# GpSimd and ScalarE share the weighted one-hots; the last two output steps run tile by tile; three weight loads move two steps later

## The edit

There are three edits. (1) The `oh_a` products of quarters 0 and 2 stay on GpSimd; quarters 1 and 3 are made on ScalarE, one activation per 42-column tile, ahead of its eight `w_hi` copies in program order. TensorE runs 1 instead of 4 filler matmuls between quarters, and VectorE's second square of the state rows moves from behind quarter 0 to behind quarter 3. (2) In the last group TensorE adds step 10 to tiles 4 and 5 first, then steps 10 and 11 to each of tiles 0 to 3, then step 11 to tiles 4 and 5. (3) While group 0's output steps run, the weight loads for group 1 are issued behind the `ost` loads of steps 5, 7 and 9 instead of 3, 5 and 7.

```diff
--- before.py
+++ after.py
@@ -271,7 +271,7 @@
         strow_s = sem("strow_s")
         rt = sem("rt")
         rt_a = sem("rt_a")
-        oh_a_s = sem("oh_a_s")
+        oh_a_s, oh_act = sem("oh_a_s"), sem("oh_act")
         rt_p = sem("rt_p")
         raw_s = [[sem(f"raw_s{a}{i}") for i in range(HC)] for a in range(2)]
         raw1_s = [sem(f"raw1_s{i}") for i in range(HC)]
@@ -551,8 +551,9 @@
                         load_o(g, j - (NF - NOST))
                 for j in range(NOST, NF):
                     load_o(g, j)
-                    if j in (NOST, NOST + 2, NOST + 4) and g + 1 < NGR:
-                        load_w(g + 1, (j - NOST) // 2)
+                    late = 2 if g == 0 else 0
+                    if j in (NOST + late, NOST + late + 2, NOST + late + 4) and g + 1 < NGR:
+                        load_w(g + 1, (j - NOST - late) // 2)
 
 
         @block.gpsimd
@@ -632,7 +633,7 @@
             batches(pool, step)
 
 
-            for k in range(4):
+            for k in (0, 2):
                 q = slice(QT[k], QT[k + 1])
                 pool.wait_ge(rt, RT_POS + (2 * k + 1))
                 pool.tensor_tensor(oh_a[:, q, :], oh_f[:, q, :], bc(tokrow[:, q], MT + 1),
@@ -896,6 +897,12 @@
             for k in range(NST):
                 act.wait_ge(stl_ps, NST + k + 1)
                 act.activation(strow[:, k, :], bank[k][:, :], ACT.Copy).then_inc(stl_sb, 1)
+
+            for k in (1, 3):
+                act.wait_ge(rt, RT_POS + (2 * k + 1))
+                for t in range(QT[k], QT[k + 1]):
+                    ins = act.activation(oh_a[:, t, :], oh_f[:, t, :], ACT.Copy, scale=tokrow[:, t:t + 1])
+                ins.then_inc(oh_act, 1)
 
             for i in range(NI):
                 act.wait_ge(xrow_s[i], 16 * B)
@@ -1257,11 +1264,11 @@
 
             for k in range(4):
                 pe.wait_ge(rt, RT_POS + (2 * k + 2))
-                pe.wait_ge(oh_a_s, k + 1)
+                pe.wait_ge((oh_a_s, oh_act)[k % 2], k // 2 + 1)
                 for t in range(QT[k], QT[k + 1]):
                     m = mm(bank[2][:, 0:MT + 1], oh_b[:, t, :], oh_a[:, t, :], t == 0, t == NT - 1)
                 if k < 3:
-                    keep_warm(4, bank[3], ident)
+                    keep_warm(1, bank[3], ident)
             m.then_inc(rt_p, 1)
             keep_warm(17, bank[3], ident)
 
@@ -1394,16 +1401,27 @@
                     pe.wait_ge(g2_s, unit(g, NF - 2) + 1)
                     pe.wait_ge(sg1_s, unit(g, NF - 1) + 1)
                     pe.wait_ge(u2_s, unit(g, NF - 1) + 1)
-                pe.wait_ge(hl_s, q + 1)
-                pe.wait_ge(ost_s[q % NOST], 16 * (q // NOST + 1))
-                for i in range(2 * n):
+                def add(i, j, done):
+                    q = ostep(g, j)
+                    pe.wait_ge(hl_s, q + 1)
+                    pe.wait_ge(ost_s[q % NOST], 16 * (q // NOST + 1))
                     for h_, w_ in ((ht_hi, 0), (ht_hi, 1), (ht_lo, 0)):
                         m = mm(bank[i][:, :], h_[:, q % 2, i // n, i % n * P:(i % n + 1) * P], ost[q % NOST][:, w_, :],
                                j == 0 and h_ is ht_hi and w_ == 0, j == NF - 1 and h_ is ht_lo)
-                    if j == NF - 1:
-                        m.then_inc(fin, 1)
-                    elif i == 2 * n - 1:
-                        m.then_inc(acc, 1)
+                    if done is not None:
+                        m.then_inc(done, 1)
+
+                if g < NGR - 1 or j < NF - 2:
+                    for i in range(2 * n):
+                        add(i, j, fin if j == NF - 1 else acc if i == 2 * n - 1 else None)
+                elif j == NF - 2:
+                    for i in range(2 * n - 2, 2 * n):
+                        add(i, j, None)
+                    for i in range(2 * n - 2):
+                        add(i, j, acc if i == 2 * n - 3 else None)
+                        add(i, j + 1, fin)
+                    for i in range(2 * n - 2, 2 * n):
+                        add(i, j + 1, fin)
 
             for g in range(NGR):
                 for j in range(NF):
@@ -1597,8 +1615,7 @@
                                       ALU.is_equal), False)
                 did(dve.tensor_tensor(oh_b[:, q, :], rows(io_b[:, :], n),
                                       bc(pi_b[:, q], P), ALU.is_equal), False)
-                if k == 0:
-                    square_state(1)
+            square_state(1)
 
             did(dve.tensor_tensor(te_cmp[:, :, :], bc(io_a[0:1, 0:MT], E - 1), rows(e8["cum"][0:1, 0:E - 1], MT),
                                   ALU.is_ge))
```

## What the kernel has to compute

```python
a = softmax(scale * x @ state.T);  xread = a @ state      # per batch, head
a2 = softmax(scale * state @ x.T); sread = a2 @ x
x = concat([xread, sread]) as rows of 512                 # 8 * (512 + 32) rows
expert_idx = argmax(cosine(x, expert_emb) / tau)          # 8 experts
for e in range(8):
    h = maximum(x[mask_e] @ w1[e], 0)                     # 512 -> 1024
    y[mask_e] = gate_w[mask_e] * (h @ w2[e])              # 1024 -> 512
g = y @ w_gate; val = y @ w_val                           # 512 -> 1536
out = (g * sigmoid(g) * val) @ w_out                      # 1536 -> 512
```

## Baseline

| what | value |
| --- | --- |
| median of three runs | 1451.49 us (1449.69 to 1452.12) |
| profiled execution: time, span | 1453.25 us, 1451.7 us |
| PE, PEld, DVE, ACT, POOL busy | 98%, 88%, 50%, 37%, 24% |
| chain that ended last | PE 91%, DMA 3%, DVE 2%, others 1% or less |
| eight `w_hi` copies of expert 1 on ScalarE (L905), first start to last end | 157.20 to 172.47 us |
| table load, square root, table load (L909, L912) | 1.28, 0.23, 1.28 us |
| exponential of the gate (L912) | 179.32 to 179.75 us |
| four `oh_a` products on GpSimd (L638), first start to last end | 162.66 to 171.72 us |
| last quarter's one-hots on VectorE (L1596, L1598) | end 169.97 and 171.10 us |
| first `xs_hi` (ACT), first `xs_lo` (DVE), first expert matmul (PE) | start at 182.11, 182.74, 183.57 us |
| one matmul of an output step, six tiles' step | 0.39 us, 4.08 us |
| last output matmul ends | 1440.9 us |

### One profiled run, no edit

One profiled execution on the slowest core, in us unless ns is written; L12 is line 12 of the kernel. 1 busy time (PEld: TensorE's weight loads), 2 busy tenths in 40 slices (PEclk: granted clock), 3 DMA queues, 4 the chain that ended last, 5 costly groups with the idle time before them and its releaser, 6 DMA issues.

```text
span 1451.7 us, 24872 instructions
## 1 busy us (share of the span) xinstructions
PE 1418.8 (98%) x7950; PEld 1280.1 (88%) x7951; DVE 724.6 (50%) x1335; ACT 530.5 (37%) x940; POOL 345.6 (24%) x426
## 2 busy tenths in 40 slices
PE   8999999999999999989999999999999999999996
PEld 8888878888888888879889989998999899989985
DVE  3777744336576453435545544544454445435531
ACT  5665422225365353333333233223323332243222
POOL 3333233232323433331024004300520061000001
PEclk9999899999999999999999999999999999999999
DMA  5663696346596574249768564847584668456723
GB/s 124 167 176 100 225 187 168 127 149 217 194 340 210 200 272 165 106 159 357 296 218 298 196 254 167 297 154 282 174 314 165 217 231 306 158 189 238 291 73 102
DMA packets 119369, 299.91 MB, mean 207 GB/s; under 512 B 53960, under 2 KB 65736, under 8 KB 110032
## 3 DMA queue, kind: packets, MB, share of 16 engines
q1 hardware_dynamic: 94432, 223.16, 45.2%
q0 software_dynamic: 19488, 65.59, 13.5%
q10 hardware_dynamic: 5328, 9.70, 2.2%
HBM read 240.70 MB, written 57.71 MB: 206 GB/s over the span
## 4 chain that ended last, share of the span: by engine, by line
PE 91%; DMA 3%; DVE 2%; ACT 1%; issue 1%; POOL 1%; SPq 1%; ACTq 0%; DVEq 0%; POOLq 0%
PE banks L1068 51%; PE banks L1364 34%; PE banks L1286 2%; PE banks L1275 1%; PE banks L1131 1%; DMA x_in<-in_x 1%; PE banks L1339 1%; DMA wst<-wsp 1%; SPq L421 1%; DMA ost<-osp 1%; PE banks L1115 0%; PE banks L1169 0%; ACT w_hi L932 0%; POOL out L764 0%; PE banks L1189 0%
## 5 line engine op out<-in xcount | busy, mean ns | idle before, releaser
L1364 PE MATMUL banks<-xo_hi,wst 128*128 128x384 f32 (+1 forms) x2016 | 490.1, 327 | 4.0 <-DVE xo_lo L1745 3.7
L1364 PEld LDWEIGHTS banks<-xo_hi,wst 128*128 128x128 f32 x2016 | 357.5, 189 | 5.2 <-issue 4.0
L1364 PE MATMUL banks<-xo_lo,wst 128*128 128x384 f32 (+1 forms) x1008 | 328.9, 326 | 0.0
L1068 PE MATMUL banks<-ost,ht_hi 128*128 128x512 f32 x816 | 252.9, 391 | 3.1 <-DMA ost<-osp 3.1
L1364 PEld LDWEIGHTS banks<-xo_lo,wst 128*128 128x128 f32 x1008 | 190.5, 189 | 0.2
L1068 PEld LDWEIGHTS banks<-ost,ht_hi 128*128 128x128 f32 x816 | 151.8, 188 | 34.2 <-issue 3.9
L764 POOL DMA_INDIRECT out<-orow,tok_c x34 | 33.6, 988 | 617.6 <-ACT orow L1015 611.5
L1068 PE MATMUL banks<-ost,ht_lo 128*128 128x512 f32 x408 | 159.0, 390 | 0.0
L1762 DVE TENSOR_TENSOR ht_lo<-hall,ht_hi 128x768 fp32r<-128x768 f32 (+1 forms) x72 | 65.8, 914 | 141.5 <-ACT ht_hi L1032 141.3
L1032 ACT ACTIVATE ht_hi<-hall 128x768 fp32r<-128x768 f32 (+1 forms) x72 | 58.2, 808 | 166.0 <-PE banks L1068 166.0
L1068 PE MATMUL banks<-w_hi,hid_hi 128*128 (+1 forms) x296 | 115.4, 390 | 0.0
(11 more groups left out here) (217 smaller groups left out, 2136.8 us busy)
## 6 DMA issues: line engine op xcount, KB each, us to landing
wst<-wsp SPq DMA_DIRECT2D x72, 1792.0 KB, 7.7
ost<-osp SPq DMA_DIRECT2D x72, 512.0 KB, 4.3
raw_a<-in_moe_w SPq DMA_DIRECT2D x48, 256.0 KB, 5.5
raw_b<-in_moe_w SPq DMA_DIRECT2D x48, 256.0 KB, 6.5
wsp<-pre_h POOLq DMA_DIRECT2D x24, 448.0 KB
wsp<-pre POOLq DMA_DIRECT2D x24, 448.0 KB, 4.0
ys<-yrow ACTq DMA_DIRECT2D x37, 256.0 KB, 3.3
x_in<-in_x SPq DMA_DIRECT2D x64, 128.0 KB, 3.0
```

Source lines behind the costliest of these rows:

```text
L1068: return pe.matmul(o, lhs, rhs, start=start, stop=stop)
L1364: m = pe.matmul(bank[s0 + to][:, 0:n], wst[c % 3][:, kt, h, wop, :], x_[:, xop_, kt, 0:n], start=start and kt == 0 and h == 0 and x_ is xo_hi,
```

## Expected

TensorE was taken to bound the kernel, so only its waits and the two ends could give time. Front +2.7, loads -2.4 and end -1.9 summed to -1.6 us, so 1449.9 us, range 1446.4 to 1453.6.

## On the chip

Change in run time: +0.16%.

The changed kernel takes 1454.68 us (median of fourteen runs) against 1452.9 us for the kernel before in the same comparison: a ratio of 1.0016, 95% interval 1.0009 to 1.0023. At 1452.9 us that is 2.3 us more (1.3 to 3.3), where 1.6 us less was forecast, and the time lies above the stated range. The ratio and its interval compare fast runs alone; three of the 28 runs (1574, 2027 and 3652 us) were slow ones, and so the ratio is not just that of the two medians.

What follows compares the result with a forecast made beforehand.

Steps and rivals of the forecast that it cites:

- the front: One-hot stage up to the first expert tile: later first xs_hi plus a chance of low clock, losing about 2.7 us.
- the load step: Group 0's output steps: weight loads two steps later give steps 6 and 8 slack, step 10 may wait a little; -2.4 us.
- a way to be slower: Strongest slower case: ScalarE's order 2 us, low clock 4, load waits only moved to steps 9 and 10; 1455.5 us.
- The start of the first tile: Front: first xs_hi starts near 183.2 instead of 182.11 us, behind ScalarE's copies and the gate work; +1.1 us.
- ScalarE's copies: Front: eight w_hi copies start only after ScalarE's last quarter (about 170.5), 1.06 us each, ending near 179 instead of 172.47.
- The half clock: First tile: after a wait of some 5 us its matmuls may run at half rate, up to +3.5 us; +1.6 taken.
- the first rows would be turned 3 us earlier: Front: TensorE turns the first rows about 3 us earlier, then waits some 5 us for ScalarE.
- The end: Last group: tiles finished every 1.36 us, first 2 us earlier; last scatter starts near 1443.4 instead of 1445.26; -1.9 us.
- its largest chance: Whole kernel: time within 0.2% of the kernel before, chance 0.50; faster by over 0.2% had 0.36, slower 0.14.

## Review

### Why the prediction was wrong: the later loads gave nothing, and they were to pay for the front

**The step that failed is the load step.** It said that weight loads issued two output steps later would leave the `ost` loads slack and take 2.4 us of 3.1 us of waits away. In the changed kernel the waits are 3.7 us, and the stretch from group 0's first output matmul to group 1's first product is 0.8 us longer (39.8 against 39.0 us). With this edit alone it was 40.2 us; six kernels that leave the loads as they were took 38.5 to 40.3 us, 39.2 on average, and the two with the edit 40.0, so again +0.8, though within the scatter. The time ratio of the edit alone was 1.0006 (0.9991 to 1.0022). That is 3.2 us off, of the 3.9 us between the forecast of -1.6 and the measured +2.3. The forecast had named this as a way to be slower, the waits only moving to steps 9 and 10, and gave "slower" a chance of 0.14 (its terms for that case add up to 1455.6 us, not the 1455.5 given).

**Why it failed.** The forecast looked at the two waits and not at the queue of bytes behind them. From the first weight load's issue to the start of the step whose `ost` load stands behind the last weight load, 24.6 us passed in the kernel before (712.39 to 737.03 us) and 24.6 us in the changed one (719.11 to 743.74). TensorE's work in that time is seven output steps and, in the old place, three turns of transposes of 0.9 us, in the new place two: 21.6 and 21.0 us without the waits. The burst itself has three weight loads of 1,792 KB and five `ost` loads of 512 KB, and one more `ost` load goes out right ahead of it: 8.7 MB, 21.6 us at the 400 GB/s that the DMA engines moved there. A load of 512 KB lands 4.3 us after its issue (median), some 3 us more than its bytes take at that rate; by this estimate the last one is there after 24.6 us. So the burst takes longer than the work beside it wherever it stands, and in the new place it stood beside less work. DMA was full for 22 us either way, from 714 to 736 us before and from 720 to 742 after, and TensorE waited at step 10 (2.50 us) and less at 6 and 8 (0.40 and 0.77 instead of 1.76 and 1.33). Moving a burst doesn't make it smaller.

What makes these steps wait was shown by taking the weight loads out from among the `ost` loads: with all three behind the last `ost` load, no wait for `ost` was left, the stretch fell to 35.4 us and the kernel took 0.9976 (0.9967 to 0.9986) of the time before. With the loads four steps apart one wait of 1.77 us stayed and the stretch was 37.4 us: there DMA had run down to 102 GB/s before the burst, but the `ost` load stood behind a weight load, and the matmul that needed it started 10.4 us after that weight load's issue. The Trainium skill, in "DMA: Bandwidth & Descriptors", section "Queues, rings and completion order", says that each DMA engine takes the descriptors of a ring in order; this wait agrees with it.

**The front was forecast well in size, less well in cause.** The front is the stretch from the first one-hot product (`oh_f`) to the transposes with which TensorE begins the second expert tile. The forecast was +2.7 us; the two traces show +2.0, and the whole one-hot edit alone showed +3.3 (32.2 against 28.9 us). Averaged, these two kernels take 31.5 us and five with the old code 29.0, so +2.5. By time the one-hot edit alone was 1.0009 (0.9996 to 1.0021), which is compatible with that and does not show it. The start of the first tile was put 1.1 us later and came 0.5 us later. ScalarE's copies stood behind its share of the one-hots as foreseen, but its eight copies took 7.7 us and not 8.5; its copy of the first turned rows came only 0.1 us later than before, and the other 0.4 us passed because VectorE finished its work on the gate first. The half clock was given 1.6 us, as a chance; it came in both traces of the whole edit, and the stretch from the first expert matmul to the next transposes took 8.8 and 10.1 us instead of 7.4, so 1.4 and 2.7 us.

But the sentence that the first rows would be turned 3 us earlier was wrong. They came 19.3 us after the first one-hot product (18.4 with the one-hot edit alone), before it was 19.4. The second square of the state rows, moved to the end, holds back SyncE's loads of expert 2's weights; DMA idles for two microseconds, and then those loads meet the first gather, whose rows were used 6.1 us after its issue instead of 3.9. Two kernels that differ in this alone show it: with the fillers cut from four to one and all one-hot products on GpSimd, the stretch took 27.4 us with the square early and 32.2 us with it late, the first gather's rows were used 4.6 and 7.3 us after its issue, and the ratios were 0.9981 (0.9968 to 0.9994) and 1.0012 (1.0001 to 1.0023). ScalarE's share is a second cause: with it and the square early the stretch took 31.6 us, so in the traces each of the two is enough by itself. By time this second one is not settled: that kernel's ratio was 0.9995 (0.9985 to 1.0006), between the other two, and its interval overlaps that of the fillers alone.

**The half clock.** After the gap ahead of the first tile the granted clock of the changed kernel read 0.50 from 184 to 186 us, which is 1.2 instead of 2.4 GHz, and a pair of matmuls took 1.05 us instead of 0.62. TensorE had run its fillers (matmuls without a use, there to keep it busy) until 178 us and then had only four transposes to do before 182.97. The Trainium skill, in "TensorE: Matmul & The Clock Gate", section "HAM oscillation — how this bites in real kernels", describes a kernel whose waits for DMA send it back to half rate, so that the next work starts slow; the trace agrees, with a gap that ended first on DMA (2.15 us) and then on VectorE (2.16 us).

**The end held.** Running the last two output steps tile by tile was forecast at -1.9 us. From the last group's first output matmul to the last scatter's start it measured -1.5 us, in the changed kernel and with this edit alone (52.1 against 53.6 us; ratio 0.9982, 0.9967 to 0.9997). The first scatter starts 1.8 us sooner, where 2 us was said. But the tiles are finished every 1.36 us, slower than the 1.27 us that GpSimd needs for a scatter, so three gaps give back 0.1 us each.

**The sum.** +2.0, +0.8 and -1.5 us make +1.3 us by the pair of traces, and the stretches between give 0.4 us back; with the averaged front it is +1.8. Measured were +2.3 us, with an interval from 1.3 to 3.3. The main cause of a slower kernel is the front, +2.0 to +3.3 us, of which the end pays back 1.5; the forecast was on the wrong side because it let the loads pay the rest. This sharing out rests on the traces. By the timings of the three edits alone, +1.3, +0.9 and -2.6 us, each with an interval of about 2 us to either side, the sum would be -0.4 us, too loose to confirm or to deny it. The measured 0.16% also lies within the 0.2% to either side to which the forecast gave its largest chance, 0.50.

### What to carry to other kernels

Before moving a load to cure a wait, add up the bytes that must land between the first of the burst and the step that needs the last, the small load just ahead included, add the time that a load takes from issue to landing beyond its bytes, and hold the sum against the compute time of that same window: where the loads take longer, move some out of the window, not along it, and put no large load ahead of a small one that is needed soon. When a step is moved later, look for everything that waits for it: here a 0.7 us square with no reader on the path held a row of loads until they met the critical gather. A gap before a burst of matmuls can cost its own length and then the half clock behind it.

### What the runs showed of the hardware that was not expected

- The loss behind a gap can be larger than the gap gained or lost: in the one-hot edit alone the first tile started 0.5 us later and took 2.7 us longer, with the clock at 0.50 or 0.51 from 186 to 192 us.
- Waits of like length in group 0's output steps did not act alike on the clock. After 2.71 us, in the kernel with the load edit alone, it read 0.56 and 0.59 in the next two stretches of 2 us; after 2.50 us in the changed kernel it stayed at 1.00, and so it did after 1.83 us and less. After 1.86 us, in the kernel with only the end changed, it read 0.51 for 2 us, and after 1.92 and 2.04 us, in the kernel with ScalarE's share and the square early and in that with one filler alone, it read 0.50 for 2 us. What decides was not tried.
- The rows of an indirect gather were used 3.9 to 4.2 us after its issue where TensorE waited for them and the DMA engines were quiet at the issue (three kernels), and 5.2, 6.1 and 7.3 us after it when 2 MB of weight loads had been issued 3 to 5 us ahead of it. Where TensorE came to them 4.0 to 4.8 us after the issue, in four other kernels, it did not wait.
